# Double-buffered raw v, earlier sums of v, and eight row one-hots of the routings made on ScalarE

## Chip, cores and metric

One core of one Trainium2 chip. The metric is the device time of one execution in microseconds. The kernel before took 752.63 us, the median of three runs (749.51 to 753.30). Engines are named as the profile names them: PE (TensorE), DVE (VectorE), ACT (ScalarE), POOL (GpSimd), SP (SyncE).

## What is computed

Attention with a pooled and a local part, and two mixture-of-experts layers with one expert per token behind it. Cut to what matters:

```python
# B, H, S, D = 4, 8, 576, 64; factor = 4
q_d, k_d, v_d = (t.reshape(B, H, 144, 4, D).mean(axis=3) for t in (q, k, v))
out_up = np.repeat(sm_attn(q_d, k_d, v_d), 4, axis=2)
out_local = softmax(scale * q @ k.T, masked to |i - j| < 4) @ v
x = (out_up + out_local) -> (2304, 512)
# layer 1: 8 experts, 512 -> 1024 -> 512
e_idx = argmax(x @ w_gate); gate = softmax(...)[e_idx] * sigmoid(x @ w_output_gate)[e_idx]
x = gate * (relu(x @ w1[e_idx]) @ w2[e_idx])
# layer 2: the same without the output gate
```

## The kernel before, in words

**Attention.** The work is cut into 36 units, written out by hand in class Order: 16 pooled units (batch b, pair of heads; `p00` to `p33`) and 20 local units (116 or 112 queries; `l0` to `l19`). The order is `p00 p01 p02 p03 l0 l1 p10 l2 p11 l3 p12 l4 p13 l5 p20 l6 p21 l7 p22 l8 p23 l9 p30 l10 p31 l11 p32 l12 p33 l13 l14 ... l19`. Every engine walks through the same slots k and does, in its own order, what falls to it: in slot k PE makes the scores of unit k, turns the probabilities of unit k-3 and multiplies those of unit k-4 by v (`scores`, `turn_probs`, `times_v`; L1120 and L1123 for pooled units, L1136 for local ones); DVE takes the maxima of unit k (L775, L780, L783), the sums of unit k-1 (L791 to L796), adds the pooled to the local output of unit k-4 (`add_pooled`, L803) and pools k and q for unit k+2 (L750, L753); POOL subtracts the maxima of local unit k (`shift`, L416), normalises unit k-1 (`normalise`, L422 for local, L425 for pooled units), and does what steps of `sum_v` are set down for the slot; ACT takes the exponentials of unit k-1 (L581, L587) and copies results out of PSUM. PE's `rows` (L1146) turns finished tokens in slot k for a tile whose last unit was k-5, once `add_pooled` has gone over it.

**The sums of v.** Pooled attention needs v summed over four neighbours. Raw v of one batch is loaded by SP into a part of `staged` that the weights use later: `raw_alone` (80 partitions x 4 x 512) and `raw_both` (128 x 4 x 256), one buffer for all batches. `sum_v(b, step)` on POOL has seven steps: 0 to 2 add up `raw_alone` (L436, L439, L442; 80x512), 3 to 5 `raw_both` in place (L444, L447, L450; 128x256), and 6 writes `v_sum_both` (L455; 128x512). For batch 0 steps 3 to 6 are DVE's (`sum_first_v`). The slots of the steps are a table in Order, `v_steps` (L84 to L88): the later ones are (6, 6, 7, 7, 8, 8, 9) for batch 1, (12, 13, 14, 14, 15, 16, 17) for batch 2 and (19, 20, 21, 22, 22, 23, 24) for batch 3. `times_v` of pooled units of batch b waits for `v_pooled` at 2b + 2; the first of these falls in slots 10, 18 and 26. SP's `load_v4(b)` waits until batch b-1 is summed:

```python
def load_v4(b):
    if b:
        sp.wait_ge(v_pooled, 2 * b)
```

and its place in SP's queue is the slot of the last step of batch b-1; behind it, in the same slot, stand the eight loads of q and k of batch b+1. The windows of v for the local units (`load_window`, L319) stand in SP's queue at the end of slots.

**The routings.** At the head of each expert layer DVE works out for each token its row in a list sorted by expert: `pos_tile` and `pos_row` (L884, L885). For each of T token tiles (18 in the first layer, 25 in the second) it makes a one-hot matrix `row_hot[:, t, :]` in bf16, 1 where the column number equals `pos_row` (L893). PE multiplies each by two columns of `values` (L1205, a pair of matmuls per tile, each tile after a wait on `row_ready`), which gives the list of token numbers; DVE copies it out (L896), POOL gathers the tokens of the first tiles (L491), while PE runs filler matmuls (`stay_busy`, L1171), and the expert tiles begin (`transpose_in` L1228, `up` L1242). ACT meanwhile takes an exponential (L618) and in the first layer splits the weights of expert 0 into high parts in eight pieces (`split_high`, L612), four of w1 and four of w2, each once its DMA has landed; DVE's `split_low` (L834) makes the low parts behind the routing: half 0 before the first tile's x, half 1 after `plan_tiles` and `place_gates`.

Of the kernel before, what the change touches and what calls it, by code (L numbers as in the profile page):

```python
# [7 lines left out]
BF16 = mybir.dt.bfloat16  # L8
# [41 lines left out]
STATIC, ROWS = 4, 2  # L50
PACK = 32
# [23 lines left out]
class Order:  # L75


    def __init__(self):
# [24 lines left out]
def attention_moe(nc, q_cols, k_cols, v_windows, v_alone, v_both, w_gates1, moe_w1, moe_w2, w_gate2, w_gate2_t, moe2_w1, moe2_w2, out):  # L103
    ctx = ExitStack()
    with ctx:
# [63 lines left out]
        raw_alone = staged[0:KEYS_ALONE, W1_SIZE:W1_SIZE + FACTOR * DM].rearrange("p (f d) -> p f d", f=FACTOR)  # L169
        raw_both = staged[:, W1_SIZE + FACTOR * DM:W1_SIZE + FACTOR * (DM + DM // 2)].rearrange("p (f d) -> p f d", f=FACTOR)  # L170
# [25 lines left out]
        def sb_routing(name, shape, dt=F32):  # L196
# [3 lines left out]
        values = sb_routing("values", [P, 8, NCOL, NTILE], BF16)  # L200
        gate_b = sb_routing("gate_b", [P, 3, NTILE], BF16)
# [25 lines left out]
        (consts, tok_table, wg_in, v4_in, pooled, v_part, v_pooled, v_cleared, selected, mask_copied, scored, s_read, shifted_in,  # L227
         s_exp, s_inv, s_norm, bank_full, bank_read, pv, out_read, x_ev, x_tr, x_copy,
         l_mm, l_part, l_sum, l_copy, sum_made, wg_padded, cleared, counted, ident_done, band_done) = [sem(n) for n in (
             "consts tok_table wg_in v4_in pooled v_part v_pooled v_cleared selected mask_copied scored s_read shifted_in "  # L230
# [3 lines left out]
         gates_ready, gates_listed, gates_copied, dve_step, pool_step, split_turn, finished, rest_zero, dst_ready,  # L234
         dst_made, y_tr, y_tr_ev, last_logits) = [sem(n) for n in (
             "shifted exp_done z_ready z_done hot_ready ranked meta_ready pairs_ready row_ready pairs_listed "
             "gates_ready gates_listed gates_copied dve_step pool_step split_turn finished rest_zero dst_ready "
# [6 lines left out]
        first_rows = [[sem(f"first_rows{j}_layer{layer}") for j in range(1, ROWS)] for layer in range(2)]  # L244
        half_tr = [sem(f"half_tr_layer{layer}") for layer in range(2)]
# [58 lines left out]
        def _(sp):  # L304
# [5 lines left out]
            def load_v4(b):  # L310
                if b:
                    sp.wait_ge(v_pooled, 2 * b)
                sp.dma_start(raw_alone, v_alone[b, :, :].rearrange("k (f d) -> k f d", f=FACTOR)).then_inc(v4_in, 16)
                sp.dma_start(raw_both, v_both[b, :, :].rearrange("k (f d) -> k f d", f=FACTOR)).then_inc(v4_in, 16)
# [14 lines left out]
            for pair in range(1, HP):  # L329
                load_qk(1, pair)  # L330
            load_window(3)
# [1037 lines left out]
```

## Time and profile before

| | |
|---|---|
| median of three runs | 752.63 us (749.51, 752.63, 753.30) |
| the profiled execution | 753.29 us |
| its span in the trace | 751.6 us |
| mean granted TensorE clock | 0.97 |
| busy: PE, DVE, ACT, POOL | 702.0, 478.0, 341.9, 194.1 us |

The span runs from the first to the last instruction of the trace. A row of a timeline has the start in us from the span's start, the duration of the instruction (or of merged ones, with their count), engine and line, operation, what it writes and reads, and in brackets how long the engine sat idle before it and what ended that. An engine takes its instructions in order. A granted clock of 1.00 is 2.4 GHz, 0.50 is 1.2 GHz.

### The profile page before, as it was taken

To read this page: it belongs to the slowest core of one execution; us is meant where nothing else is said; L and a number is where in the kernel's file an instruction comes from. 1 tells how busy PE (TensorE), PEld (TensorE's weight loads), DVE (VectorE), ACT (ScalarE), POOL (GpSimd) and SP (SyncE) were. 2 spreads that over 40 slices of the span, in tenths; PEclk is the share of its full clock that TensorE was granted. 3 is DMA by queue.
4 is the path that set the end of the run, shared out by engine and by line. 5 is a ranking of instruction groups with operands and counts; after the bars stand their busy time and mean duration, and the time that the engine had idled before them with its cause. 6 is when DMAs were issued, how large, how long until landed. Compare 5 with 4: busy or idle time off the path is not lost.

```text
span 751.6 us, 15799 instructions
## 1 busy us (share of the span) xinstructions
PE 702.0 (93%) x4903; PEld 571.0 (76%) x4904; DVE 478.0 (64%) x958; ACT 341.9 (45%) x569; POOL 194.1 (26%) x263
## 2 busy tenths in 40 slices
PE   4887897999999999999999889999999999999993
PEld 2665675878887788887778677888888888888883
DVE  8878894896699797889888778214346414545110
ACT  4456675462455353555444321225455425565221
POOL 5767872101112112121111001112222212222111
PEclk9979999799999999999999998999999999999998
DMA  9874238596066444456444305314446514651100
GB/s 309 274 260 149 88 102 288 210 368 243 32 200 222 151 149 165 144 176 240 153 153 154 140 15 173 109 43 153 152 152 201 207 43 144 207 204 40 43 28 18
DMA packets 47016, 118.44 MB, mean 158 GB/s; under 512 B 6079, under 2 KB 6079, under 8 KB 46528
## 3 DMA queue, kind: packets, MB, share of 16 engines
q1 hardware_dynamic: 35984, 88.49, 35.2%
q0 software_dynamic: 7200, 22.55, 8.7%
q10 hardware_dynamic: 3792, 6.87, 2.4%
q8 instruction: 25, 0.41, 0.2%
q14 instruction: 15, 0.12, 0.0%
HBM read 100.84 MB, written 18.09 MB: 158 GB/s over the span
## 4 chain that ended last, share of the span: by engine, by line
PE 66%; DVE 13%; issue 8%; POOL 5%; ACT 3%; DVEq 2%; DMA 1%; SPq 0%; POOLq 0%; ACTq 0%
PE psum L1277 17%; PE psum L1242 16%; PE psum L1248 9%; PE psum L1282 8%; PE psum L1257 4%; DVE w_lo L834 3%; PE psum L1171 3%; DVE psum L993 2%; PE psum L1228 2%; DVE l_now L993 1%; DVE hid_lo L982 1%; PE psum L1298 1%; POOL prob L416 1%; PE psum L1205 1%; PE psum L1091 1%
## 5 line engine op out<-in xcount | busy, mean ns | idle before, releaser
L834 DVE TENSOR_TENSOR w_lo<-staged,w_hi 128x1024 f32 (+1 forms) x128 | 148.0, 1219 | 26.0 <-issue 23.3
L1277 PE MATMUL psum<-w_hi,hid_hi 128*128 128x512 f32 x352 | 141.7, 403 | 3.6 <-ACT hid_hi L667 2.0
L1242 PE MATMUL psum<-w_hi,x_hi 128*128 128x512 f32 x352 | 143.4, 407 | 1.6 <-ACT x_hi L645 1.6
L982 DVE TENSOR_TENSOR hid_lo<-psum,hid_hi 128x1024 fp32r<-128x1024 f32 x44 | 53.7, 1220 | 141.8 <-ACT hid_hi L674 125.6
L1242 PE MATMUL psum<-w_lo,x_hi 128*128 128x512 f32 x352 | 140.7, 400 | 0.0
L1277 PE MATMUL psum<-w_lo,hid_hi 128*128 128x512 f32 x352 | 137.9, 392 | 0.0
L612 ACT ACTIVATE w_hi<-staged 128x1024 f32 (+1 forms) x128 | 125.5, 1049 | 6.0 <-DMA staged<-in_moe_w 3.5
L639 ACT ACTIVATE y_sb<-psum,gate_list 128x512 f32<-128x512 f32 x43 | 29.6, 689 | 200.3 <-PE psum L1282 200.3
L993 DVE CUSTOM_DVE_ANT_0 psum<-y_sb,wg 128x512 f32<-128x512 f32 x168 | 109.8, 723 | 0.0
L1248 PE MATMUL psum<-w_hi,x_lo 128*128 128x512 f32 x352 | 90.0, 398 | 3.5 <-DVE x_lo L976 3.5
L659 ACT ACTIVATE hid<-psum 128x1024 f32<-128x1024 f32 x44 | 45.1, 1026 | 101.7 <-PE psum L1248 101.7
L1282 PE MATMUL psum<-w_hi,hid_lo 128*128 128x512 f32 x352 | 87.1, 389 | 0.0
L1248 PEld LDWEIGHTS psum<-w_hi,x_lo 128*128 128x128 f32 x352 | 65.7, 188 | 21.5 <-DVE x_lo L976 6.1
L1277 PEld LDWEIGHTS psum<-w_hi,hid_hi 128*128 128x128 f32 x352 | 66.2, 188 | 17.8 <-issue 4.8
L1242 PEld LDWEIGHTS psum<-w_hi,x_hi 128*128 128x128 f32 x352 | 67.0, 190 | 15.6 <-DVE w_lo L834 2.0
L1242 PEld LDWEIGHTS psum<-w_lo,x_hi 128*128 128x128 f32 x352 | 67.0, 190 | 14.8
L1282 PEld LDWEIGHTS psum<-w_hi,hid_lo 128*128 128x128 f32 x352 | 66.1, 188 | 13.7
L1277 PEld LDWEIGHTS psum<-w_lo,hid_hi 128*128 128x128 f32 x352 | 66.2, 188 | 13.1
L976 DVE TENSOR_TENSOR x_lo<-psum,x_hi 128x512 fp32r<-128x512 f32 x44 | 30.2, 686 | 49.5 <-ACT x_hi L645 40.7
L508 POOL DMA_INDIRECT out<-y_sb,dst_now x22 | 22.6, 1026 | 115.4 <-ACT y_sb L639 115.4
L491 POOL DMA_INDIRECT x_in<-x_rows,src_now x19 | 23.4, 1229 | 99.1 <-PE psum L1228 99.1
L674 ACT ACTIVATE hid_hi<-psum 128x1024 fp32r<-128x1024 f32 x42 | 43.1, 1027 | 10.6 <-PE psum L1257 10.4
(194 smaller groups left out, 875.0 us busy)
## 6 DMA issues: line engine op xcount, KB each, us to landing
staged<-in_moe_w SPq DMA_DIRECT2D x128, 512.0 KB, 5.4
y_rows<-y_sb POOLq DMA_DIRECT2D x21, 256.0 KB, 4.6
v_win<-in_v_windows SPq DMA_DIRECT2D x20, 256.0 KB, 3.1
kT<-in_k_cols SPq DMA_DIRECT2D x16, 296.0 KB, 7.0
qT<-in_q_cols SPq DMA_DIRECT2D x16, 288.0 KB, 7.8
x_rows<-x_out ACTq DMA_DIRECT2D x18, 256.0 KB, 2.7
staged<-in_v_alone SPq DMA_DIRECT2D x4, 640.0 KB, 5.6
staged<-in_v_both SPq DMA_DIRECT2D x4, 512.0 KB, 7.0
```

Of the source, the lines that this page charges most:

```text
L612: a.activation(w_hi[:, bass.ds(slot + c * PIECE, PIECE)], staged[:, c * PIECE:(c + 1) * PIECE], ACT.Copy).then_inc(hi_done[half], 1)
L659: a.activation(hid[:, :].rearrange("p (c n) -> p c n", c=2), psum[:, 0:2, :], ACT.Relu).then_inc(h_ev, 1)
L674: a.activation(hid_hi[:, :, :].rearrange("p (c k) n -> p c (k n)", c=2), psum[:, 2:4, :], ACT.Copy).then_inc(hT_hi, 1)
L834: w.tensor_tensor(w_lo[:, at], staged[:, c * PIECE:(c + 1) * PIECE], w_hi[:, at].bitcast(F32), ALU.subtract).then_inc(lo_done[half], 1)
L976: w.tensor_tensor(lo, psum[:, 4, :], hi.bitcast(F32), ALU.subtract).then_inc(x_inT_ev, 1)
L982: w.tensor_tensor(lo, psum[:, 2:4, :], hi.bitcast(F32), ALU.subtract).then_inc(hT_lo, 1)
L993: w.tensor_tensor_reduce(psum[:, 6 + e % 2, :], y_sb[:, :], wg2[:, e, :], 1.0, 0.0, ALU.mult, ALU.add, l_now[:, e:e + 1]).then_inc(l_step, 1)
L1242: m.matmul(psum[:, c, :], x_hi[:, i, :], wt[:, o:o + 512], start=(i == 0 and wt is w_hi), stop=False)
L1248: ins = m.matmul(psum[:, c, :], x_lo[:, i, :], w_hi[:, o:o + 512], start=False, stop=(i == KD - 1))
L1257: ins = m.transpose(psum[:, 2 + i // 4, (i % 4) * P:(i % 4 + 1) * P], hid[:, i * P:(i + 1) * P], ident[:, :])
L1277: m.matmul(psum[:, 5, :], hid_hi[:, i, :], wt[:, o:o + DM], start=(i == 0 and wt is w_hi), stop=False)
L1282: ins = m.matmul(psum[:, 5, :], hid_lo[:, i, :], w_hi[:, o:o + DM], start=False, stop=(i == KF - 1))
```

## The change

Three parts. Raw v gets two buffers, used in turn by even and odd batches, with a semaphore each; `load_v4(b)` waits for batch b-2, and the loads of q and k are issued with it. The table of `v_steps` is moved up. And the last 3 (first layer) and last 5 (second) one-hots are made by ACT, as relu(1 - |column - pos_row|), by two activations each; DVE makes `minus_row` for it, and PE waits for `act_rows` ahead of those tiles.

```diff
+BY_ACT = 3, 5
-        for b, slots in ((0, (2, 2, 2)), (1, (6, 6, 7, 7, 8, 8, 9)), (2, (12, 13, 14, 14, 15, 16, 17)),
-                         (3, (19, 20, 21, 22, 22, 23, 24))):
+        for b, slots in ((0, (2, 2, 2)), (1, (6, 6, 6, 7, 7, 8, 8)), (2, (11, 12, 13, 13, 14, 15, 16)),
+                         (3, (19, 20, 21, 21, 22, 22, 23))):
...
-        raw_alone = staged[0:KEYS_ALONE, W1_SIZE:W1_SIZE + FACTOR * DM].rearrange("p (f d) -> p f d", f=FACTOR)
-        raw_both = staged[:, W1_SIZE + FACTOR * DM:W1_SIZE + FACTOR * (DM + DM // 2)].rearrange("p (f d) -> p f d", f=FACTOR)
+        raw_starts = (W1_SIZE, DM)
+        raw_alone = [staged[0:KEYS_ALONE, o:o + FACTOR * DM].rearrange("p (f d) -> p f d", f=FACTOR) for o in raw_starts]
+        raw_both = [staged[:, o + FACTOR * DM:o + FACTOR * (DM + DM // 2)].rearrange("p (f d) -> p f d", f=FACTOR)
+                    for o in raw_starts]
...
+        minus_row = sb_routing("minus_row", [P, max(BY_ACT)])
+        apart = sb_routing("apart", [P, 2, P], BF16)
...
             def load_v4(b):
-                if b:
-                    sp.wait_ge(v_pooled, 2 * b)
-                sp.dma_start(raw_alone, ...).then_inc(v4_in, 16)
-                sp.dma_start(raw_both, ...).then_inc(v4_in, 16)
+                if b >= 2:
+                    sp.wait_ge(v_pooled, 2 * (b - 1))
+                sp.dma_start(raw_alone[b % 2], ...).then_inc(v4_in[b % 2], 16)
+                sp.dma_start(raw_both[b % 2], ...).then_inc(v4_in[b % 2], 16)
...
+            load_v4(1)
             load_window(3)
             for slot in order.slots:
                 for b, _, last in order.v_steps[slot]:
-                    if last and b + 1 < B:
-                        load_v4(b + 1)
-                        for pair in range(HP if b + 2 < B else 0):
+                    if last and b + 2 < B:
+                        load_v4(b + 2)
+                        for pair in range(HP):
                             load_qk(b + 2, pair)
...
                 if layer == 0:
                     split_high(0, 0, 0)
+                act.wait_ge(rows_placed, layer + 1)
+                for i in range(BY_ACT[layer]):
+                    if i >= 2:
+                        act.wait_ge(act_rows, layer * BY_ACT[0] + i - 1)
+                    a.activation(apart[:, i % 2, :], iota_b[:, :], ACT.Abs, bias=minus_row[:, i:i + 1]).then_inc(rows_apart, 1)
+                    act.wait_ge(rows_apart, layer * BY_ACT[0] + i + 1)
+                    a.activation(row_hot[:, T - BY_ACT[layer] + i, :], apart[:, i % 2, :], ACT.Relu, bias=1.0,
+                                 scale=-1.0).then_inc(act_rows, 1)
+                if layer == 0:
                     split_high(1, 0, 0)
...
                 chain.link(w.tensor_copy(pos_row[:, 0:T], pos_i[:, 2, 0:T]))
+                w.tensor_scalar(minus_row[:, 0:BY_ACT[layer]], pos_row[:, T - BY_ACT[layer]:T], -1.0, None, ALU.mult).then_inc(rows_placed, 1)
...
-                for t in range(T):
+                for t in range(T - BY_ACT[layer]):
                     w.tensor_scalar(row_hot[:, t, :], iota_b[:, :], pos_row[:, t:t + 1], None,
                                     ALU.is_equal).then_inc(row_ready, 1)
...
                 for t in range(T):
-                    pe.wait_ge(row_ready, (0, TOK_TILES)[layer] + t + 1)
+                    if t < T - BY_ACT[layer]:
+                        pe.wait_ge(row_ready, (0, TOK_TILES - BY_ACT[0])[layer] + t + 1)
+                    else:
+                        pe.wait_ge(act_rows, layer * BY_ACT[0] + t - (T - BY_ACT[layer]) + 1)
```

In `sum_v` and `sum_first_v` only the buffer's name changes (`raw_both[b % 2]`), and the wait on `v4_in` counts per buffer.

## Rows read from the trace of the kernel before

**Rows 1.** The page's chain that ended last, share of the span by engine

```profile
PE 66%; DVE 13%; issue 8%; POOL 5%; ACT 3%; DVEq 2%; DMA 1%; SPq 0%; POOLq 0%; ACTq 0%
```

**Rows 2.** Timeline of POOL in attention: start, us, engine, line, operation, [idle before]

```profile
32.41 1.04 POOL L416 TENSOR_TENSOR prob<-prob,row_max 128x512 f32<-128x512 f32 x1
...
38.93 1.05 POOL L416 TENSOR_TENSOR prob<-prob,row_max 128x512 f32<-128x512 f32 x1
...
41.03 1.04 POOL L455 TENSOR_TENSOR v_sum_both<-staged,select 128x512 f32<-128x512 f32 x1
...
46.33 1.04 POOL L416 TENSOR_TENSOR prob<-prob,row_max 128x512 f32<-128x512 f32 x1 [3.27 <-DVE row_max L783]
...
53.92 1.04 POOL L416 TENSOR_TENSOR prob<-prob,row_max 128x512 f32<-128x512 f32 x1 [0.95 <-DVE row_max L783]
...
59.52 0.73 POOL L444 TENSOR_TENSOR staged<-staged 128x256 f32<-128x256 f32 x1
60.21 1.04 POOL L416 TENSOR_TENSOR prob<-prob,row_max 128x512 f32<-128x512 f32 x1
...
71.97 1.04 POOL L416 TENSOR_TENSOR prob<-prob,row_max 128x512 f32<-128x512 f32 x1 [2.21 <-DVE row_max L783]
...
75.82 1.27 POOL L436 TENSOR_TENSOR v_sum_alone<-staged 80x512 f32<-80x512 f32 x1 [1.66 <-DMA staged<-in_v_both]
...
79.28 1.04 POOL L416 TENSOR_TENSOR prob<-prob,row_max 128x512 f32<-128x512 f32 x1
...
85.10 1.04 POOL L416 TENSOR_TENSOR prob<-prob,row_max 128x512 f32<-128x512 f32 x1
...
90.51 1.04 POOL L416 TENSOR_TENSOR prob<-prob,row_max 128x512 f32<-128x512 f32 x1 [0.56 <-DVE row_max L783]
```

**Rows 3.** Timeline of DVE in attention

```profile
34.41 0.68 DVE L794 TENSOR_REDUCE row_sum<-prob 128x8 f32<-128x520 f32 x1
...
70.48 0.69 DVE L780 TENSOR_TENSOR prob<-psum,mask 128x512 f32<-128x512 f32 x1 [0.85 <-PE psum L1091]
```

**Rows 4.** Timeline of PE in attention

```profile
39.38 0.66 PE L1146 MATMUL psum<-ident,qT 128*128 128x128 f32 x4 [0.75 <-DVE qT L803]
42.21 0.82 PE L1120 MATMUL psum<-turned,v_sum_both 128*128 128x144 f32 x2 [2.18 <-POOL v_sum_both L455]
...
68.91 0.48 PE L1120 MATMUL psum<-turned,v_sum_both 128*128 128x144 f32 x2 [1.84 <-POOL v_sum_both L455]
```

**Rows 5.** Windows: stretch, busy PE, PEld, DVE, ACT, POOL, granted clock, DMA share, GB/s

```profile
40.00:42.00 2.00, 0.03 (x1) 0.00 (x0) 1.40 (x4) 1.60 (x3) 2.00 (x2) 0.82 0.00 0
42.00:44.00 2.00, 1.79 (x18) 1.16 (x22) 0.94 (x2) 0.24 (x1) 1.07 (x2) 0.50 0.78 205
50.00:52.00 2.00, 2.00 (x30) 1.44 (x32) 1.86 (x4) 1.27 (x3) 1.31 (x2) 0.62 1.05 399
68.00:70.00 2.00, 1.09 (x23) 0.78 (x27) 1.59 (x4) 0.52 (x2) 1.76 (x2) 1.00 0.42 143
```

**Rows 6.** Timeline of SP's queue: two window loads

```profile
35.22 1.92 SPq L319 DMA_DIRECT2D v_win<-in_v_windows  x2
```

**Rows 7.** Timelines of ACT, DVE and PE in the two routings

```profile
135.77 1.06 ACT L612 ACTIVATE w_hi<-staged 128x1024 fp32r<-128x1024 f32 x1 [1.57 <-DMA staged<-in_moe_w]
...
135.98 0.18 DVE L885 CAST pos_row<-pos_i 128x18 f32<-128x18 int32 x1
...
137.24 3.00 DVE L893 TENSOR_SCALAR row_hot<-iota_b,pos_row 128x128 bf16<-128x128 bf16 x18
...
137.63 2.93 PE L1205 MATMUL psum<-values,row_hot 128*128 128x26 bf16 x36
...
447.71 4.14 DVE L893 TENSOR_SCALAR row_hot<-iota_b,pos_row 128x128 bf16<-128x128 bf16 x25
```

**Rows 8.** Groups by line, ACT: busy us, mean ns, idle before

```profile
L587 ACT ACTIVATE dprob<-psum,dmax 72x144 f32<-72x144 f32 x64 | 23.2, 374 | 5.7 <-DVE dmax L776 5.7
...
L538 ACT ACT_TABLE_LOAD x1 | 1.3, 1283 | 1.8 <-issue 1.8
```

More of the change, by code:

```diff
@@ L225, in attention_moe @@
         tr, ps_o, ps_x = 4, 5, 7
-        (consts, tok_table, wg_in, v4_in, pooled, v_part, v_pooled, v_cleared, selected, mask_copied, scored, s_read, shifted_in,
+        (consts, tok_table, wg_in, pooled, v_part, v_pooled, v_cleared, selected, mask_copied, scored, s_read, shifted_in,
          s_exp, s_inv, s_norm, bank_full, bank_read, pv, out_read, x_ev, x_tr, x_copy,
          l_mm, l_part, l_sum, l_copy, sum_made, wg_padded, cleared, counted, ident_done, band_done) = [sem(n) for n in (
-             "consts tok_table wg_in v4_in pooled v_part v_pooled v_cleared selected mask_copied scored s_read shifted_in "
+             "consts tok_table wg_in pooled v_part v_pooled v_cleared selected mask_copied scored s_read shifted_in "
              "s_exp s_inv s_norm bank_full bank_read pv out_read x_ev x_tr x_copy "
@@ L244, in attention_moe @@
         first_rows = [[sem(f"first_rows{j}_layer{layer}") for j in range(1, ROWS)] for layer in range(2)]
+        v4_in = [sem(f"v4_in{i}") for i in range(2)]
         half_tr = [sem(f"half_tr_layer{layer}") for layer in range(2)]
@@ L310, in load_v4 @@
             def load_v4(b):
-                if b:
-                    sp.wait_ge(v_pooled, 2 * b)
-                sp.dma_start(raw_alone, v_alone[b, :, :].rearrange("k (f d) -> k f d", f=FACTOR)).then_inc(v4_in, 16)
-                sp.dma_start(raw_both, v_both[b, :, :].rearrange("k (f d) -> k f d", f=FACTOR)).then_inc(v4_in, 16)
+                if b >= 2:
+                    sp.wait_ge(v_pooled, 2 * (b - 1))
+                sp.dma_start(raw_alone[b % 2], v_alone[b, :, :].rearrange("k (f d) -> k f d", f=FACTOR)).then_inc(v4_in[b % 2], 16)
+                sp.dma_start(raw_both[b % 2], v_both[b, :, :].rearrange("k (f d) -> k f d", f=FACTOR)).then_inc(v4_in[b % 2], 16)
             def load_window(i):
@@ L757, in sum_first_v @@
             def sum_first_v():
-                dve.wait_ge(v4_in, 32)
+                dve.wait_ge(v4_in[0], 32)
                 dve.wait_ge(v_cleared, 1)
                 for f in (1, 2):
-                    chain.link(w.tensor_tensor(raw_both[:, 0, :], raw_both[:, 0, :], raw_both[:, f, :], ALU.add))
+                    chain.link(w.tensor_tensor(raw_both[0][:, 0, :], raw_both[0][:, 0, :], raw_both[0][:, f, :], ALU.add))
                 for s in range(2):
                     rows, cols = slice(s * KS, (s + 1) * KS), slice(s * D, (s + 1) * D)
-                    part = [raw_both[rows, f, :].rearrange("p (a d) -> p a d", a=HP) for f in (0, 3)]
+                    part = [raw_both[0][rows, f, :].rearrange("p (a d) -> p a d", a=HP) for f in (0, 3)]
                     ins = w.tensor_tensor(v_sum_both[rows, 0, :, cols], part[0], part[1], ALU.add)
```

22 lines of the change are left out of this document (11 added, 11 removed).

## The prediction

> **What bounds the kernel now.** I read first the page's chain that ended last. TensorE carries two thirds of the span [rows 1], nearly all of it in the two expert layers, which this change doesn't touch outside the two routings. So I read only where the change acts: the attention stage and the two routings behind it and behind the first expert layer.
>
> In attention no engine is full. Each pair of slots (one pooled unit, one local unit) goes round a loop: DVE takes the row maxima, POOL shifts, ACT takes the exponentials, DVE sums, POOL normalises, PE turns and multiplies. The timeline of POOL [rows 2] shows the pace as the distance of two shifts: 5.41 us from 85.10 to 90.51, where POOL has little else, but 6.29 from 53.92 to 60.21, 7.31 from 71.97 to 79.28, and 5.82 from 79.28 to 85.10, where the sums of v lie between them. The sums run in POOL's queue, in front of shifts and normalisations that DVE and PE wait for. Three places stand out. PE stands idle 2.18 us at 42.21 and 1.84 us at 68.91, until POOL's last step of batches 1 and 2 [rows 4]. POOL itself stands idle 1.66 us at 75.82, until the raw v of batch 3 has landed [rows 2]. And TensorE's granted clock is 0.82 in the stretch of the first stall, 0.50 in the next, and 0.62 in the stretch 50 to 52 [rows 5], so its lower level, 1.2 GHz, lasted about ten microseconds; in the stretch of the second stall it is 1.00, 2.4 GHz.
>
> **The raw buffers.** Batch b's raw v may now be loaded once batch b-2 is summed. The batch 3 load is issued behind batch 1's last step, near 40 us, and not at 68.8. POOL's wait of 1.66 us goes. What is moved on SP's queue: the two transfers of batch 1 stand ahead of one window load at the start; the two of batch 3, and the eight of q and k behind them, now stand in slot 8 ahead of the window load of local unit 5, which was issued at 35.2 to 37.1 [rows 6] and is now behind a wait for POOL's step near 40 us. It is multiplied first in slot 17, after 60 us, so this costs nothing; with that cover gone it would cost the 8 us or so of delay. POOL's queue gets no DMA.
>
> **Sums of batch 1.** Step 2 (1.27 us by its like at 75.82 [rows 2]) is moved from behind to ahead of shift 7, at 32.41. So shift 7 starts at 33.7, its sums on DVE at 35.5 and not 34.41, and everything behind them on DVE is 1.1 late [rows 3], the add of the pooled output too. PE's transposes (0.66 us), which wait for that add at 39.38 [rows 4], start at 40.5 and end at 41.1. On POOL the last step no longer has the shift of slot 9 and a normalisation ahead of it: these fill 38.93 to 41.03, 2.1 us, so it ends at 40.0 and not 42.07. PE may start at 41.1, not at 42.21: 1.1 us gained. What is late next is DVE's add. Bounds: 0 (the delayed shift eats it) and 2.1 (DVE catches up); I take 1.1, for the rows give it step by step.
>
> **Sums of batch 2.** Slots 13 and 14 had steps 1, 2 and 3, (2 x 1.27 + 0.73 = 3.27 us), so the three other operations take 6.29 - 3.27 = 3.0. Now they hold steps 2, 3 and 4, 1.27 + 2 x 0.73 = 2.73 us: 5.75 for the pair, 0.5 gained. The last step is a slot earlier, before shift 17, so the stall of 1.84 us at 68.91 goes; but DVE was busy with pooling k and q and was idle only 0.85 before its next maxima at 70.48 [rows 3]. So DVE is late next, and 0.9 is gained, not 1.8. Bounds 0.4 and 1.8.
>
> **Sums of batch 3.** The stretch from 71.97 to 79.28 is POOL work back to back but for the wait, so its 1.66 us are gained: the pair falls to 5.65, still above the 5.41 at which DVE's loop takes over. Then comes the price of packing: slots 21 and 22 hold steps 2 to 5, 1.27 + 3 x 0.73 = 3.46 us, where they had steps 2 to 4; with the 3.0 this is 6.5 against 5.82, so 0.65 is given back. Net 1.0; bounds 0.2 (the earlier data only lets POOL wait for DVE) and 1.7.
>
> Attention: 1.1 + 0.5 + 0.9 + 1.0 = 3.5 us.
>
> **The clock.** In the stretch before the first stall the longest idle time of PE falls from 2.18 us to about 1.2 (DVE's pooling is 1.1 late, so the scores of slot 10 start about as much later). The second stall, 1.84 us, did not cost the clock [rows 4, 5]. So I expect that it stays at 2.4 GHz here. Its worth: shift 11 to shift 13, 46.33 to 53.92, is 7.59 us with two sum steps in it; at the other pace it would be 3.0 + 2 x 1.27 = 5.5 (POOL's content). That is 2.1 us; bounds 0 (the clock falls all the same) and 3.
>
> **The one-hots.** DVE makes 18 in 3.00 us and 25 in 4.14, 0.167 us each, and PE follows with a pair of matmuls each, 36 in 2.93 us [rows 7]. DVE is spared 3 x 0.167 = 0.5 and 5 x 0.167 = 0.8 us, and gets one small negation, at most the 0.18 of its neighbour pos_row. But what ends here is PE's last pair, and PE still has to go through three and five pairs behind DVE's last row. What a pair takes with all rows ready no row shows; it lies between 0 and the 0.163 of now. I take 0.12, nearer to the upper end, since the pairs follow DVE without idle time in the rows. Gain: 3 x 0.045 - 0.1 = 0.0 and 5 x 0.045 - 0.1 = 0.1 to 0.2, together 0.2; bounds -0.2 and 1.1. It goes on to the gathers, PE's filler matmuls and the first tile unchanged.
>
> ACT has to be in time. Its nearest row is an activation with a per-row bias, 0.374 us at 72x144 [rows 8]: two per one-hot, 0.75, so 2.25 us for three and 3.75 for five. In the first routing ACT ends its fourth split at 136.83, where pos_row was ready at 136.16, so it is done at 139.1; PE wants the first at about 137.7 + 15 x 0.163 = 140.1. In the second routing ACT has nothing to do: from 446.6 (447.71 less the 1.1 from pos_row to the first one-hot) to 450.3, wanted from about 451.2. The cover is 0.9 to 1.0 us; with it gone every later microsecond costs one. Behind the new wait on ACT stand the four splits of the second half of expert 0, some 2 us late at first; they are paced by their DMAs, and who waits for them is DVE's split_low of that half, which comes only after the first half's, the first tile's x and the plan of the tiles. So nothing waits.
>
> The Trainium skill's page ScalarE: Activation LUTs (Rules for kernel authors) speaks against this edit: relu and the like belong on VectorE. The rows agree on the price, 0.75 against 0.167 us. By the rule read as a sum it would cost 8 x 0.58 = 4.7 us; I set it at nothing, for ACT works beside DVE here.
>
> **Sum.** Profiled execution 753.29 us (span 751.6), 0.66 above the median 752.63. 753.29 - 3.5 - 0.2 = 749.6 with the clock as before, and 747.5 with it held. A measurement can tell about 0.5% from no change, 3.8 us, so 748.9 and 756.4 are the borders.
>
> **Rivals.**
> 1. The stalls shrink, the clock falls all the same: 749.6. For it: PE is still idle near 37 and 40 us, and the level lasted long once it had fallen. Chance 0.28.
> 2. POOL's packing takes back what it gives: shift 7 and its loop are the bound of batch 1 (0 in place of 1.1), the 0.5 goes, batch 3 nets 0.2, the second stall still gives 0.9, and the clock falls: 753.3 - 1.1 - 0.2 = 752.0. For it: five shifts in [rows 2] start with no idle time before them. Against: DVE's idle times. Chance 0.18.
> 3. Nothing is gained, since the freed waits turn into others of their size (the batch 1 load crowds the start, DVE's sums of batch 0 set the pace): 753. Chance 0.06.
> 4. Slower: the two functions of a one-hot aren't in one table, so each switch loads one. A load is 1.28 us in the trace, once in the whole run [rows 8]. Two per one-hot make it 0.75 + 2.56 = 3.3: three end at 146.8, not 140.5, and five at 463.1, not 452.2: 6.3 + 10.9 = 17 us lost, 764 to 767 us. It decides from 0.9 us of load in the first routing. Against: exponentials, copies and relu already share one load. The Trainium skill's page ScalarE: Activation LUTs (Table sets: the hidden batching unit) puts relu and abs in every set; by that no load comes. Chance 0.06.
>
> **How the numbers follow.** The forecast, 747.5, has 0.42, by the step of the clock, the least sure one. Its own range is 745.5 to 749. With rivals 1 and most of 2 the range goes to 751.5. Faster by over 0.5%: nearly all of the forecast and about 0.4 of rival 1, 0.50; within: 0.45; slower: 0.05.
>
> **What would show it.** Right: PE idle before its pooled product at about 41 us by under 1 us, none near 67; no POOL idle behind a DMA near 74; distances of shifts 5.7 to 5.8 in slots 13 to 15 and 6.5 in 21 to 23; granted clock 1.0 from 40 to 52; 15 and 20 row one-hots on DVE, ACT's done before PE's last DVE pair; routings shorter by 0.2 at most. Wrong: attention ends less than 2 us earlier; the 0.5 clock stretch is still there; a table load beside the one-hots; PE waiting for ACT there.

## The result and the profile after

The changed kernel takes 747.68 us (median of 20 runs, 746.11 to 752.58). The kernel before, run beside it, takes 754.11 us (20 runs, 749.51 to 759.56). The ratio is 0.9919, with a 95% interval of 0.9903 to 0.9935: 0.8% faster. In a second set, the changed kernel took 747.44 us against 754.68, 0.9904 [0.9884, 0.9924]. The profiled execution took 746.92 us with a span of 745.1; the one of before took 753.29 with 751.6, so 6.4 us are to be found between the two profiles.

The first view to read again is the timeline of POOL in attention: the shifts (they answer to [rows 2]), batch 1's last step of the sums at 39.65, and batch 3's first at 70.27:

```profile
25.83 1.04 POOL L423 TENSOR_TENSOR prob<-prob,row_max 128x512 f32<-128x512 f32 x1 [0.74 <-DVE row_max L799]
...
39.65 1.04 POOL L462 TENSOR_TENSOR v_sum_both<-staged,select 128x512 f32<-128x512 f32 x1
...
46.05 1.04 POOL L423 TENSOR_TENSOR prob<-prob,row_max 128x512 f32<-128x512 f32 x1 [1.55 <-DVE row_max L799]
...
51.62 1.04 POOL L423 TENSOR_TENSOR prob<-prob,row_max 128x512 f32<-128x512 f32 x1
...
57.34 1.05 POOL L423 TENSOR_TENSOR prob<-prob,row_max 128x512 f32<-128x512 f32 x1
...
62.75 1.05 POOL L423 TENSOR_TENSOR prob<-prob,row_max 128x512 f32<-128x512 f32 x1 [0.56 <-DVE row_max L799]
...
68.16 1.04 POOL L423 TENSOR_TENSOR prob<-prob,row_max 128x512 f32<-128x512 f32 x1 [1.56 <-DVE row_max L799]
...
70.27 1.28 POOL L443 TENSOR_TENSOR v_sum_alone<-staged 80x512 f32<-80x512 f32 x1
...
73.72 1.05 POOL L423 TENSOR_TENSOR prob<-prob,row_max 128x512 f32<-128x512 f32 x1
...
80.25 1.04 POOL L423 TENSOR_TENSOR prob<-prob,row_max 128x512 f32<-128x512 f32 x1
...
85.66 1.04 POOL L423 TENSOR_TENSOR prob<-prob,row_max 128x512 f32<-128x512 f32 x1 [1.26 <-DVE row_max L799]
```

Two shifts of the kernel before, those of slots 5 and 17, are needed beside [rows 2]:

```profile
25.34 1.04 POOL L416 TENSOR_TENSOR prob<-prob,row_max 128x512 f32<-128x512 f32 x1 [0.74 <-DVE row_max L783]
...
65.62 1.04 POOL L416 TENSOR_TENSOR prob<-prob,row_max 128x512 f32<-128x512 f32 x1 [0.86 <-DVE row_max L783]
```

From the first to the last of these shifts (slots 5 and 25) POOL needs 59.83 us; before it was 65.17, from 25.34 to 90.51. That is 5.34 us less, and the distances say where: 2.79 up to slot 13 (28.58 to 25.79), 0.57 between slots 13 and 15 (6.29 to 5.72), 0.94 between 17 and 19 (6.35 to 5.41), 1.75 between 19 and 21 (7.31 to 5.56), and 0.71 given back between 21 and 23 (5.82 to 6.53). The step at 70.27 has no idle time behind a DMA, where before POOL stood for 1.66 us. The first shift itself is 0.49 later than before, since the first q and k landed later in this execution, so attention as a whole ends 4.8 us sooner (129.19 to 124.41, where DVE starts on the first routing).

PE in the place of the first stall [rows 4], and the windows of the same places as [rows 5]:

```profile
41.01 0.66 PE L1163 MATMUL psum<-ident,qT 128*128 128x128 f32 x4 [0.75 <-DVE qT L819]
41.51 0.41 PE L1137 MATMUL psum<-turned,v_sum_both 128*128 128x144 f32 x2
```

```profile
40.00:42.00 2.00, 1.25 (x11) 0.87 (x11) 1.75 (x6) 0.22 (x1) 2.00 (x3) 1.00 0.20 38
42.00:44.00 2.00, 1.40 (x46) 0.90 (x45) 1.52 (x4) 1.57 (x4) 1.33 (x2) 1.00 0.95 262
50.00:52.00 2.00, 1.58 (x43) 1.36 (x45) 1.51 (x5) 1.95 (x10) 2.00 (x3) 1.00 1.04 399
```

The product over the sums follows the transposes with no idle time, and those wait for DVE's add, as the prediction said. The granted clock is 1.00, that is 2.4 GHz, where it was 0.82, 0.50 and 0.62.

The routings [rows 7]: timeline of DVE in the first, then of ACT and PE there, and the second on DVE.

```profile
131.20 0.18 DVE L901 CAST pos_row<-pos_i 128x18 f32<-128x18 int32 x1
131.41 0.17 DVE L902 TENSOR_SCALAR minus_row<-pos_row 128x3 f32<-128x3 f32 x1
...
132.53 2.52 DVE L910 TENSOR_SCALAR row_hot<-iota_b,pos_row 128x128 bf16<-128x128 bf16 x15
135.69 0.18 DVE L913 CAST src_list<-psum 128x26 int32<-128x26 f32 x1 [0.64 <-PE psum L1225]
...
440.02 0.18 DVE L901 CAST pos_row<-pos_i 128x25 f32<-128x25 int32 x1
...
441.58 3.33 DVE L910 TENSOR_SCALAR row_hot<-iota_b,pos_row 128x128 bf16<-128x128 bf16 x20
445.74 0.18 DVE L913 CAST src_list<-psum 128x26 int32<-128x26 f32 x1 [0.83 <-PE psum L1225]
```

```profile
131.80 0.39 ACT L632 ACTIVATE apart<-iota_b,minus_row 128x128 bf16<-128x128 bf16 x1
132.22 0.31 ACT L634 ACTIVATE row_hot<-apart 128x128 bf16<-128x128 bf16 x1
...
133.49 0.31 ACT L634 ACTIVATE row_hot<-apart 128x128 bf16<-128x128 bf16 x1
```

```profile
132.91 2.74 PE L1225 MATMUL psum<-values,row_hot 128*128 128x26 bf16 x36 [0.78 <-DVE row_hot L910]
135.48 4.71 PE L1188 MATMUL psum<-ones,earlier 128*128 128x128 f32 x40
```

From pos_row to src_list it takes 4.49 us in the first routing and 5.72 in the second; before, 4.61 (135.98 to 140.59) and 5.98 (446.22 to 452.20). ACT ends its third row at 133.80, long before PE gets there. The last row to read is that of the table loads, one in the whole run as in [rows 8], beside ACT's two new groups:

```profile
L632 ACT ACTIVATE apart<-iota_b,minus_row 128x128 bf16<-128x128 bf16 x8 | 3.1, 387 | 5.7 <-DVE minus_row L902 5.7
L634 ACT ACTIVATE row_hot<-apart 128x128 bf16<-128x128 bf16 x8 | 2.5, 309 | 0.3
L545 ACT ACT_TABLE_LOAD x1 | 1.3, 1283 | 1.8 <-issue 1.8
```

The rest of the 6.4 us isn't the change's own work. PE's 40 filler records behind the first routing took 4.71 us at clock 1.00; before they took 6.27, with the clock at 0.56 and 0.58 from 140 to 144. The first tile's product then starts 5.69 us sooner (147.87 to 142.18), against 4.90 at src_list, so 0.8 us come from there. Nearly half a microsecond of this is lost again in the first tiles of the first expert layer: its later tiles run 5.2 us sooner. Another 1.0 us comes ahead of the second routing, where pos_row is 6.20 us sooner (446.22 to 440.02): the clock was 0.80, 0.50 and 0.84 from 436 to 442 before, and 1.00 in the changed kernel's same place, 430 to 440. With the 0.26 of the second routing this makes 6.5 us, the difference of the two spans. So about 1.3 us of it, 0.8 - 0.5 + 1.0, lie outside the places that the change touches.

### The profile page after: what moved, and what is told of

Its sections match the earlier page's. It is cut to its first block, busy times and chain, and to the rows that moved or that the text cites. A ratio compares the mean times of both kernels' runs of the same rounds, so it can differ in the third digit from the quotient of the medians.

```text
span 745.1 us, 15809 instructions
## 1 busy us (share of the span) xinstructions
PE 693.7 (93%) x4903; PEld 563.3 (76%) x4904; DVE 476.8 (64%) x952; ACT 345.9 (46%) x585; POOL 193.9 (26%) x263
## 4 chain that ended last, share of the span: by engine, by line
PE 60%; DVE 17%; issue 9%; POOL 5%; ACT 3%; DVEq 2%; DMA 2%; ACTq 0%; POOLq 0%; SPq 0%
PE psum L1297 16%; PE psum L1262 15%; PE psum L1268 8%; PE psum L1302 8%; DVE w_lo L850 4%; PE psum L1277 4%; DVE psum L1010 2%; PE psum L1248 2%; DMA staged<-in_moe_w 1%; DVE l_now L1010 1%; POOL prob L423 1%; DVE hid_lo L999 1%; PE psum L1188 1%; DVE x_lo L993 1%; PE psum L1225 1%
## 5 line engine op out<-in xcount | busy, mean ns | idle before, releaser
L1277 PE MATMUL psum<-ident,hid 128*128 128x128 f32 x352 | 46.5, 276 | 1.7 <-ACT hid L675 1.7
```

What stands on the lines that cost most here:

```text
L1277: ins = m.transpose(psum[:, 2 + i // 4, (i % 4) * P:(i % 4 + 1) * P], hid[:, i * P:(i + 1) * P], ident[:, :])
```

## The experiments

All ratios are to the kernel before, timed beside each. Where two profiles are compared, times are counted from the first shift above, that of slot 5, since it starts at 25.03 to 25.83 in these executions.

**Batch 1's steps back.** From the changed kernel:

```diff
-        for b, slots in (..., (1, (6, 6, 6, 7, 7, 8, 8)), ...
+        for b, slots in (..., (1, (6, 6, 7, 7, 8, 8, 9)), ...
```

> The changed kernel with batch 1's sums put back to slots (6, 6, 7, 7, 8, 8, 9). Theory (the stall near 42 us is what costs the clock): PE is idle again for about 2 us before its first pooled product of batch 1, the granted clock is 0.5 for some ten microseconds behind it, and the distance of the shifts of slots 11 and 13 is 7 to 7.6 us, not 5.6; attention ends 2.5 to 3 us later than in the changed kernel, ratio to before about 0.996. Rival (the clock falls for a reason elsewhere, by chance): the stall is back but the clock stays, and only 0.3 to 1.1 us are lost, ratio about 0.993.

Measured: 750.11 us, ratio 0.9934 [0.9908, 0.996]. Timeline of PE, of POOL's two shifts, and the windows (the stretches 44 to 50, left out, are at 0.50 too):

```profile
42.38 0.69 PE L1137 MATMUL psum<-turned,v_sum_both 128*128 128x144 f32 x2 [2.37 <-POOL v_sum_both L462]
```

```profile
46.38 1.04 POOL L423 TENSOR_TENSOR prob<-prob,row_max 128x512 f32<-128x512 f32 x1 [3.14 <-DVE row_max L799]
...
54.49 1.04 POOL L423 TENSOR_TENSOR prob<-prob,row_max 128x512 f32<-128x512 f32 x1 [1.48 <-DVE row_max L799]
```

```profile
40.00:42.00 2.00, 0.01 (x1) 0.00 (x0) 1.22 (x4) 1.60 (x3) 2.00 (x3) 1.00 0.02 8
42.00:44.00 2.00, 1.61 (x18) 0.99 (x22) 1.11 (x2) 0.20 (x1) 1.24 (x2) 0.63 0.62 188
...
50.00:52.00 2.00, 2.00 (x18) 1.34 (x19) 1.91 (x4) 1.17 (x3) 1.27 (x3) 0.50 1.06 403
```

The stall is back, and the low clock behind it; the next two shifts are 8.11 us apart, not 5.57. Attention ends at 127.38, 3.28 us later than the changed kernel's by the count from the first shift. So batch 1's slots carry more than half of what attention gained.

**The stall filled with products.** This keeps the late sums and gives PE something to do while it waits:

```diff
+                    if b == 1 and pair == 0:
+                        pe.wait_ge(sum_made, HP + 1)
+                        for _ in range(18):
+                            m.matmul(psum[:, ps_o + 1, 120:248], earlier[:, :], ones[:, :], start=True, stop=True)
                     pe.wait_ge(v_pooled, 2 * b + 2)
```

> The changed kernel with the packing steps of batch 1 back at slots 6,6,7,7,8,8,9 (as in e1_b1_old_slots) and 18 products of constants (128x128) put on PE just ahead of the first product over batch 1's sums of v, where e1 had PE idle for 2.37 us. The sums come as late as in e1. Theory (the granted clock is what most of the batch 1 term is): PE stays at 1.00 from 42 to 54 us, the two shifts that e1 had 8.11 us apart (46.38 to 54.49) come 5.5 to 6.0 us apart, and attention ends 2.0 to 2.6 us sooner than e1's 127.38, so at 124.8 to 125.4; time 1.5 to 2.5 us under e1's 750.11. Rival (the late sums themselves cost it, the clock nothing): still over 7 us apart, attention still ends at 127 or later, since the 18 products can't bring the sums sooner.

Measured: 751.02 us, 0.9971 [0.9947, 0.9996]; attention ended at 126.55, later than expected. The timeline of PE says why:

```profile
39.57 4.18 PE L1138 MATMUL psum<-ones,earlier 128*128 128x128 f32 x36
43.59 0.41 PE L1141 MATMUL psum<-turned,v_sum_both 128*128 128x144 f32 x2
```

18 products are 36 records and 4.18 us, so they ran on behind the end of the stall. That explains 1.49 us of the lateness (the table below has it). At the shift of slot 25 e5 is 1.90 us ahead of e1 by the count from the first shift, and 1.35 of these are lost again behind it, at the very end of attention, where PE stood 0.52 us at 121.62 behind no engine's work and the clock was at 0.59 from 124 to 126. But the windows show the clock held (the same stretches as in e1):

```profile
40.00:42.00 2.00, 2.00 (x20) 2.00 (x19) 1.34 (x3) 1.57 (x3) 2.00 (x3) 1.00 0.03 8
42.00:44.00 2.00, 2.00 (x20) 1.85 (x21) 0.84 (x2) 0.00 (x0) 0.98 (x1) 1.00 0.76 246
...
50.00:52.00 2.00, 1.97 (x64) 1.49 (x53) 1.97 (x4) 1.66 (x9) 2.00 (x3) 1.00 1.05 397
```

and the two shifts are 5.87 us apart (46.59 to 52.46). So I ran it again with fewer:

```diff
-                        for _ in range(18):
+                        for _ in range(10):
```

> As e5_b1_old_fill, with 10 products of constants in place of 18: each showed as two records of 0.116 us, so that 18 took 4.18 us and pushed the first product over batch 1's sums from 42.1 to 43.59; 10 should take 2.3 us and end just as the sums come. Theory (clock): granted clock 1.00 from 42 to 54, that product starts at about 42.0 to 42.4, the next two shifts 5.5 to 6.0 us apart, and attention ends 1.3 to 1.6 us sooner than e5's 126.55, at 125.0 to 125.3 with first landings as in e5. Rival (the late sums cost it): attention ends at 126.5 or later.

Measured: 748.85 us, 0.9921 [0.9897, 0.9944]. The clock had already fallen at 38 us here, ahead of the products (0.50 in the stretch 38 to 40, 0.67 in 40 to 42), so that the products took longer than expected, and it was back at 1.00 from 42 on:

```profile
40.00 3.03 PE L1138 MATMUL psum<-ones,earlier 128*128 128x128 f32 x20
42.87 0.41 PE L1141 MATMUL psum<-turned,v_sum_both 128*128 128x144 f32 x2
```

The shifts came 5.89 and 5.71 us apart, as expected; attention ended at 125.73, past the 125.0 to 125.3 expected, with the clock at 0.83 between 80 and 90 us.

The three executions together divide the batch 1 gain. The table counts from the first shift; "own delay" is how much later than e1's the product over the sums starts by this count, through the added products.

```
                        product over sums   shift of slot 13   own delay   13 less own delay
e1, stall, no products        16.86              28.97             -              -
e5, 18 products               18.35              27.22            1.49          25.73
e9, 10 products               17.62              26.50            0.76          25.74
changed kernel                15.68              25.79             -              -
```

Between e5 and e9 the delay passes on one to one (0.73 at the product, 0.72 at the shift). Carried on to no delay, both give 25.7: a kernel with the late sums and with the clock held would be where the changed kernel is. By this reckoning the clock is worth some 3.2 us here (28.97 to 25.7), and the sums being ready 1.2 us sooner add nothing to that; no run has the late sums, the clock held and no delay. The part that is measured without carrying on is 2.47 us (28.97 to 26.50) for e9, even with its own delay in it.

This is a reading of three traces, and the times of the whole kernel do not bear it out. Against its own kernel before, e5 is slower than e1 (0.9971 against 0.9934) where 1.5 to 2.5 us less than e1's 750.11 were expected, and e9's 0.9921 has an interval that overlaps e1's.

**One raw buffer, with the new slots.**

```diff
-                if b >= 2:
-                    sp.wait_ge(v_pooled, 2 * (b - 1))
+                if b:
+                    sp.wait_ge(v_pooled, 2 * b)
...
-        raw_starts = (W1_SIZE, DM)
+        raw_starts = (W1_SIZE, W1_SIZE)
```

with the loads of raw v at their places of before.

> The changed kernel with a single raw buffer and load_v4 at its old places in SP's queue; the new slots stay. Prediction's theory (the second buffer takes away POOL's wait of 1.66 us): the wait is back at the first step of batch 3, 1 to 1.7 us lost, ratio 0.994. Rival (the slots alone do it, for batch 3's load is now issued behind slot 16, near 62 us, and lands near 69, before the first step near 70): POOL waits for no DMA, ratio 0.992 as the changed kernel.

Measured: 749.49 us, 0.9932 [0.9907, 0.9957]. Neither expectation fits fully. POOL waited for no DMA, since batch 2's packing, a slot earlier and without the stalls, now frees the buffer at 62 us and not at 68.8, and the load lands before batch 3's first step (issued at 61.69 and 62.06 in e7, 6.1 and 6.9 us to landing, the step at 69.73). But the shifts of slots 19 and 21 were 7.46 us apart, with a gap on PE between them that no engine's work ended (the profile calls that "issue"). I repeated it:

> The same kernel as e2_one_buffer, whose profile showed a gap of 2.27 us on PE at 69 to 71.2 us that no work of another engine ended, while the 16 DMA engines were busy at 0.94 to 1.01 with batch 3's load of v, and PE at 0.50 for 7 us after it. If the gap belongs to the kernel (its load of v then stands in the way of something PE needs), it is there again, 1 us or longer, and so is the low clock behind it; attention ends at 126 to 127.5. If it was an accident of one execution, the gap is absent, the shifts from 67.97 on come 5.4 to 5.8 us apart until batch 3's packing, and attention ends at 124.5 to 125.5.

Measured: 749.64 us, 0.9948 [0.9921, 0.9974]. Timeline of PE and windows:

```profile
67.95 0.66 PE L1125 MATMUL psum<-ident,prob 128*128 128x128 f32 x4
70.87 0.83 PE L1162 MATMUL psum<-ident,qT 128*128 128x128 f32 x4 [2.27 <-issue]
```

```profile
68.00:70.00 2.00, 0.60 (x6) 0.36 (x4) 1.77 (x4) 1.11 (x2) 2.00 (x3) 1.00 0.87 321
70.00:72.00 2.00, 1.13 (x6) 0.97 (x6) 1.60 (x4) 0.26 (x1) 2.00 (x3) 0.80 0.06 25
72.00:74.00 2.00, 2.00 (x41) 1.39 (x44) 0.01 (x1) 0.63 (x2) 1.23 (x1) 0.50 0.37 134
```

The gap is there again, 2.27 us as in e2, with the clock at 0.50 behind it (here from 72 to 74, in e2 from 72 to 78), so it belongs to the kernel. The DMA view gave a lead: q8, the queue that the profile calls instruction, moves a packet every 4.3 to 7.2 us in the changed kernel (at 58.3, 64.7 and 70.3 among others), but here at 57.9 and then only at 68.2, when the load of 1.15 MB is nearly through; in e2 at 58.2 and 68.6. To see whether it is the time of the load that does it, I kept both buffers and held batch 3's load back to that same time:

```diff
-                    sp.wait_ge(v_pooled, 2 * (b - 1))
+                    sp.wait_ge(v_pooled, 6 if b == 3 else 2 * (b - 1))
...
-                    if last and b + 2 < B:
-                        load_v4(b + 2)
+                    if last and b in (0, 2):
+                        load_v4((2, 0, 3)[b])
+                    if last and b + 2 < B:
```

> The changed kernel, both raw buffers kept, but batch 3's load of raw v waits until batch 2's is packed, as in e2 and e7 with their one buffer. It tells the buffer from the time at which its transfer runs. Theory (with the packing steps' new slots the second buffer is worth what it moves the transfer away from: while 1.15 MB of raw v fills the 16 DMA engines at 62 to 70 us, the next block of PE's instructions comes 4 us late, and PE stands): the gap of about 2.27 us that no engine's work ends is on PE again at 68.5 to 71.5, the q8 instruction packet that the changed kernel shows at 64 is missing until 68, attention ends at 126 to 127, time 749.5. Rival (the gap hangs on the one buffer, through a wait that the profile does not name): no gap, attention ends at 124 to 125, time as the changed kernel's.

Measured: 746.95 us, 0.9901 [0.9874, 0.9928]. My theory fell: the load was issued at 62.12 and 62.49, the DMA share was 0.79 to 1.14 from 64 to 70, and there was no gap; the two shifts were 5.57 us apart. In this execution a q8 packet came at 62.10, just ahead of the load, and the next at 70.64, and PE did not stand. Whether the gap depends on which of the two comes first, or on something else of the single buffer, stays open. A long distance between packets doesn't make the gap by itself: in e12, below, it is 10.8 us (59.2 to 70.0) with no such gap. The kernel before has the pattern in small: 11.2 us between packets (61.2 to 72.4) around its batch 3 load, and PE idle for 0.97 us behind "issue" at 74.86.

The Trainium skill's page DMA: Bandwidth & Descriptors (Queues, rings and completion order) says that each DMA engine takes turns between its queues packet by packet. By that a small transfer wouldn't have to wait for a whole load; no run here shows what held the q8 packet.

What is shown: with the new slots, one buffer loses some 2 us by the medians (though the intervals overlap the changed kernel's) and 2.6 us in e7's trace up to slot 25 (62.40 against 59.83, from the first shift); an early start of the transfer isn't what the second buffer is needed for; and POOL has no wait for the data either way.

**Two buffers, with all the old slots.** The other corner:

```diff
-        ... (1, (6, 6, 6, 7, 7, 8, 8)), (2, (11, 12, 13, 13, 14, 15, 16)), (3, (19, 20, 21, 21, 22, 22, 23))
+        ... (1, (6, 6, 7, 7, 8, 8, 9)), (2, (12, 13, 14, 14, 15, 16, 17)), (3, (19, 20, 21, 22, 22, 23, 24))
```

> The changed kernel with all packing steps back at the slots of before; the second raw buffer and ScalarE's rows stay. With e4 (old slots, one buffer), e2 and e7 (new slots, one buffer) and the changed kernel it fills the four corners. Theory: the waits of PE for the sums are back (2.2 to 2.4 us at about 42, 1.8 at about 69) and with the first the clock at 0.50 for 8 to 10 us, but POOL waits for no DMA ahead of batch 3's first step, so the two shifts that before had 7.31 apart (71.97 to 79.28) come 5.5 to 5.8 apart if the clock is up there; attention ends 2.9 to 3.9 us later than the changed kernel's 124.4 at equal first landings; time 751 to 752, 0.995 to 0.997 of before. Rival (the second buffer alone carries the gain): 0.993 or less. Rival (it is worth nothing without the new slots): over 6.5 us between those shifts, time 753 or more.

Measured: 753.06 us, 0.9981 [0.9954, 1.0008], so no gain that can be told from none; of the expectations the rival's "nothing without the new slots" is nearest. POOL did not wait for a DMA at 75.28, as the theory had it, but the two shifts were 7.99 us apart (72.90 to 80.89). Windows:

```profile
68.00:70.00 2.00, 1.22 (x6) 0.80 (x6) 1.48 (x3) 0.23 (x1) 1.64 (x2) 0.69 0.34 131
70.00:72.00 2.00, 2.00 (x46) 1.29 (x43) 0.59 (x1) 0.30 (x2) 0.00 (x0) 0.50 0.03 8
...
76.00:78.00 2.00, 2.00 (x12) 1.69 (x11) 1.93 (x6) 1.19 (x2) 1.27 (x2) 0.50 0.21 69
```

The second stall (1.84 us again, at 68.78) took the clock down for some 10 us here. In the profile of before a stall of the same 1.84 us had not [rows 4, 5]; there the clock was 1.00 from 52 on through attention. The profiled execution was the slowest of the twelve (759.47), so the trace is not that of a typical run: its attention ends 7.2 us later than the changed kernel's by the count from the first shift, where 2.9 to 3.9 were expected. The ratio, over all twelve, is what shows that the second buffer without the new slots gains nothing.

**ScalarE's rows alone, and the rest without them.** To the kernel before only this is added, with the parts of ACT, DVE and PE that go with it:

```diff
+BY_ACT = 3, 5
```

> The kernel before with the one-hots on ACT as the only change. Theory: 0.3 to 0.6 us faster than before, ratio 0.9995, attention as before with its stall, its fallen clock and its DMA wait. Rival: 1.3 us, ratio 0.998. If ACT were late it would be slower.

Measured: 754.63 us, 0.9994 [0.9974, 1.0014]. pos_row to src_list: 4.49 (138.09 to 142.58) and 5.73 us, as in the changed kernel; both stalls in attention there, 2.38 and 1.83 us, and the clock low behind each (again the slowest execution of its twelve, 756.54). And the changed kernel without them, the activations, `minus_row` and `apart` gone too:

```diff
-BY_ACT = 3, 5
+BY_ACT = 0, 0
```

> The changed kernel with all one-hots on DVE. Theory (PE's pairs behind DVE's last row take most of what DVE is spared): the stretch from DVE's pos_row to src_list is 0.2 us longer in the first routing and 0.35 in the second, 0.3 to 0.6 us in all, ratio 0.9925. Rival (all of DVE's time was on the path): 0.5 + 0.8 = 1.3 us.

Measured: 748.52 us, 0.9919 [0.9895, 0.9942]; timeline of DVE in the first routing:

```profile
130.79 0.18 DVE L891 CAST pos_row<-pos_i 128x18 f32<-128x18 int32 x1
...
132.05 3.00 DVE L899 TENSOR_SCALAR row_hot<-iota_b,pos_row 128x128 bf16<-128x128 bf16 x18
135.40 0.18 DVE L902 CAST src_list<-psum 128x26 int32<-128x26 f32 x1 [0.35 <-PE psum L1214]
```

4.61 us, and 5.98 (440.69 to 446.67) in the second. The rows are worth 0.12 + 0.26 = 0.38 us in the traces and nothing that the times can tell.

**A version that might beat both.** Batch 3's seven steps one to a slot, and one more row for ACT in each routing:

```diff
-BY_ACT = 3, 5
+BY_ACT = 4, 6
...
-                         (3, (19, 20, 21, 21, 22, 22, 23))):
+                         (3, (17, 18, 19, 20, 21, 22, 23))):
```

> The changed kernel with two further edits that the trace keeps apart: batch 3's seven packing steps one in each of slots 17 to 23 (19,20,21,21,22,22,23 in the changed one), and ScalarE making 4 and 6 one-hots instead of 3 and 5. Theory: the shifts that were 6.53 us apart (73.72 to 80.25, two packing steps in slot 21 and two in 22) come 5.4 to 5.8 apart, attention ends 0.5 to 1.0 us sooner than 124.41 (first landings as in the changed kernel's profile); each stretch from pos_row to the packing of src_list shrinks by 0.10 to 0.17 us (4.49 and 5.72 before). Together about 1 us: 746.7 against the changed kernel's 747.7. Rival (POOL has slack there and the 6.53 us is the clock's or DVE's): attention ends within 0.3 us of 124.4 and no time is gained. Rival for the rows (ScalarE becomes the last): the stretches stay or grow by up to 0.3 us.

Measured: 747.98 us, 0.9937 [0.9903, 0.9971]. In the timeline of POOL the pair that was 6.53 us apart is now at the pace of DVE's loop:

```profile
72.98 1.05 POOL L423 TENSOR_TENSOR prob<-prob,row_max 128x512 f32<-128x512 f32 x1 [0.33 <-DVE row_max L799]
...
78.40 1.05 POOL L423 TENSOR_TENSOR prob<-prob,row_max 128x512 f32<-128x512 f32 x1 [0.86 <-DVE row_max L799]
```

5.42 us, and attention 1.15 us shorter by the count from the first shift. The routings shrank by 0.06 us each (4.43 and 5.66), under the 0.10 expected. Then both again, side by side:

> The changed kernel itself, beside e11 on the same chip. Both theories: 0.990 to 0.994 of the kernel before. If attention ends at 124.4 within 0.4 us with the shifts 5.57, 5.72, 5.41, 5.56 and 6.53 us apart again, the readings of its first profile stand; the granted clock in the routings may differ.

> e6_b3_spread_rows4_6 once more, beside e10. Theory (batch 3's packing costs 0.7 to 1.1 us in slots 21 and 22 and nothing when spread; the two rows 0.34): attention ends 0.7 to 1.2 us sooner than in e10 at equal first landings, median 0.5 to 1.5 us under e10's. Rival (what is gained in attention is given back behind it, where the first rows of the layer wait for transfers and for PE's own fillers): median within 0.4 us of e10's.

Measured: 747.44 us, 0.9904 [0.9884, 0.9924], for the changed kernel, and 746.86 us, 0.9893 [0.9871, 0.9914], for the other. The medians are 0.6 us apart, but the earlier pair had them 0.3 the other way, and the intervals overlap nearly whole. Spreading batch 3 gains about 1 us up to the shift of slot 25 in the traces (0.90 between e10 and e11, though only 0.41 of it is left at the end of attention, less than the 0.7 to 1.2 expected; e11's profile is of the slowest of its six runs, 752.68). That it beats the changed kernel isn't shown by the times. In e10's profile the distances were 5.56, 6.61, 5.87, 5.41, 5.56 and 6.51: two differ from its first profile, 6.61 in place of 5.72 and 5.87 in place of 5.41, and the clock is 0.79 and 0.50 there, from 50 to 54, with no stall of PE for the sums ahead of it. But PE had stood just before, behind no engine's work:

```profile
49.03 0.33 PE L1108 MATMUL psum<-kT,qT 64*64 64x64 f32 x4 [0.97 <-issue]
```

The same gap is in all five profiles that have both buffers, batch 1's new slots and batch 3's load issued at 40 to 41 us: 0.53 us in the changed kernel's first profile, 0.69 in e3, 0.71 in e6, 0.97 in e10 and 1.03 in e11. The clock fell behind the last two and not behind the first three. In e8, whose load comes at 62 us, PE doesn't stand there, nor does it in e2 and e7 with their one buffer. So the early start that the second buffer allows may have a price of its own; e8's median, 746.95, isn't worse than the changed kernel's. That the load makes the gap, and the gap the low clock, is not shown.

## Why the prediction was right, and where it was not

The forecast was 747.5 us; the median is 747.68. The sum held, and so did most terms, but two were right for other reasons than the text gave. That the forecast comes within 0.2 us is in part luck: it took 5.8 us off a profiled execution of 753.29, and the medians of 20 runs are 6.4 apart, from 754.11; between the two profiles 5.65 us are the change's own (5.27 and 0.38), 1.3 lie elsewhere, and 0.49 are lost at the late start.

- **Attention, 5.6 us with the clock; measured 5.34** to the shift of slot 25 (5.27 to its end, after the 0.49 of the late start).
- **Batch 2.** The pair of slots 13 and 14: 0.5 predicted, 0.57 measured. The last step: 0.9 predicted and 0.94 measured, with DVE late next, half of what the stall on PE suggested.
- **Packing batch 3.** 0.65 predicted, 0.71 measured; e6 shows that it is the packing, for it goes when the steps are spread.
- **The split of batch 1: wrong.** The text had 1.1 for the sums and 2.1 for the clock. The total of 3.2 was right up to a few tenths (3.18 between e1 and the changed kernel at slot 13), but e5 and e9 put the clock at 2.5 to 3.2 and the sums' own part at 0.7 to nothing. Each step that the text followed came as it said: counted from the first shift, the product over the sums starts 1.2 us sooner. The step that failed is the next one, that all behind this product comes as much sooner: by the table above the shift of slot 13 would be no later with the product at e1's place and the clock held. The bound of 0 ("the delayed shift eats it") was nearer than the 1.1 taken. The clock's term read only the pair of slots 11 to 13 (7.59 to 5.57, 2.02 measured); but the low level also covers the slot before it, from 42 us on.
- **Batch 3's data, 1.66 us, credited to the second buffer: right in size (1.75), wrong in cause.** e2, e7 and e8 show no wait of POOL for the data once batch 2 is packed sooner, with one buffer or with a late load. Under the new slots the second buffer avoids another loss, the gap of 2.27 us on PE, which the text didn't foresee; under the old ones (e12) it removes the wait and the time doesn't move.
- **"The second stall did not cost the clock": true of one execution.** In e4 and e12 a stall of the same size did, for some 10 us. Where that happens, taking the stall away is worth more than the 0.9 us of this one profile; how often it happens isn't shown, as both are profiles of the slowest run of their kernel.
- **The one-hots.** 0.2 predicted, 0.38 measured, by the pair of products. PE ended 0.32 us behind DVE's last row before and 0.60 with three pairs more to do, so a pair takes about 0.09 us with its rows ready, not the 0.12 taken: 3 x (0.163 - 0.094) - 0.07 = 0.14 against 0.12 measured. The 0.07 is what `minus_row` delays the rows behind it (1.26 us from pos_row to the first row, now 1.33), where 0.1 was taken. ACT's two activations took 0.39 and 0.31, 0.635 a row as they overlap, not 0.75, and it was never waited for.
- **Rivals.** The clock did not fall as in rival 1 in the first profile, though it still can: in e10 from 50 to 56, in e11 there and from 38 to 42 too (0.52 and 0.62). Rival 2 was nearer in one of its parts, 0 in place of 1.1 for the sums of batch 1. Rival 4 is out: one table load in the run. The Trainium skill's page ScalarE: Activation LUTs (Table sets: the hidden batching unit) says that abs and relu are in every set; the trace agrees, for no second load stands beside them. The rule of the Trainium skill's page ScalarE: Activation LUTs (Rules for kernel authors) is to use VectorE for relu. The trace agrees that one row is cheaper there, 0.167 us against 0.635. As a sum that would have cost 8 x 0.47 = 3.7 us; the trace shows a gain of 0.38 instead, for ACT worked beside DVE.
- **The remainder.** 0.8 us at PE's filler products behind the first routing and 1.0 us ahead of the second, where the clock was up in this execution and down in the one before, less the half microsecond that the first tiles gave back. The prediction had nothing for it. In e1 and e5 the same 40 records took 6.17 and 6.34 us again, and in e4, with the old slots, 4.71.

The clock's part of the explanation rests on the traces of e5 and e9, in one place of the kernel. For the whole difference the granted clock of every run allows an estimate. Its mean is 0.978 over the 26 runs of the changed kernel and 0.970 over 62 runs of the kernel before, and within either kernel a run with a clock lower by 0.01 is some 3.3 us longer. That would put 2.7 of the 5.9 us between the two means down to the clock. It is a correlation over runs on several chips and doesn't say where in the kernel the clock differs.

## What to carry to other kernels

When a short stall is followed by a stretch of low clock, price the stretch as well as the stall, and test it by putting products of constants into the stall: that tells the clock's worth from that of the late data in a trace, if the products end with the stall. Look at which run was profiled, too: where runs of one kernel spread by 10 us, a single trace may be of the slowest. Moving small steps of a side task to earlier slots was worth more here than a second buffer; a buffer's worth must be read with the new order of the work, as the wait that it removes may go without it. Work for an idle engine was free here at four times the price per piece, but gains only what the follower needs less: here 0.07 us a row, since PE had to go through the pairs anyway.

## What the runs showed of the hardware that I had not expected

- The granted clock differs between executions of one kernel: attention's stretch 50 to 54 us was at 1.00 in one profile of the changed kernel and at 0.79 and 0.50 in another, with the same instructions; PE had stood 0.53 us at 49 us in the one and 0.97 us in the other. Single runs of one kernel spread over 6.5 us (changed) and 10 us (before).
- Of three profiles with PE idle for 1.83 or 1.84 us at about 69 us, one kept 1.00 behind it (before), and two fell to 0.50 (e4 and e12).
- PE stood for 2.27 us in two of two profiles with one raw buffer and the new slots, behind no engine's work, while a load filled the DMA engines (0.87 to 1.01) and the instruction queue's packets came 10.3 us apart in place of 4.3 to 7.2. With the load at the same time and two buffers it did not happen. Packets 10.8 us apart in e12 went with no such gap.
- 18 products of 128x128 in fp32 show as 36 records of 0.116 us each, so a filler counted by products takes twice as long as one counted by records.
